# Reordering the loads and stores of a recurrence that runs beside an MLP, and a separate place for one chunk's exponentials

**Profile.** The page is one execution under the profiler, slowest core; times in us unless marked ns, Lnnn a source line. Parts: engine busy times, 40 slices in busy tenths (PEclk is TensorE's granted clock), DMA queues, the critical chain, the costliest instruction groups (busy, mean ns, idle before and its releaser), DMA issues.

```text
span 591.9 us, 8947 instructions
## 1 busy us (share of the span) xinstructions
PE 582.1 (98%) x3662; PEld 529.2 (89%) x3662; DVE 226.3 (38%) x453; ACT 200.8 (34%) x396; POOL 124.7 (21%) x96
## 2 busy tenths in 40 slices
PE   8999999999999999999999999999999999999997
PEld 7899998888998888899999999999999999999997
DVE  6667645556545333413131313132313131323222
ACT  5765644456534454511113311113211111111111
POOL 3868233323200244410004400004400000000000
PEclk9999999999999999999999999999999999999999
DMA  6976456555220122210001310001000000001011
GB/s 260 351 257 262 172 130 162 145 151 143 73 53 14 49 99 97 99 50 0 1 1 49 102 46 0 1 1 49 2 0 1 2 0 1 1 0 45 1 44 45
DMA packets 35342, 43.83 MB, mean 74 GB/s; under 512 B 18670, under 2 KB 27878, under 8 KB 35302
## 3 DMA queue, kind: packets, MB, share of 16 engines
q1 hardware_dynamic: 35302, 43.26, 22.7%
HBM read 38.85 MB, written 4.40 MB: 73 GB/s over the span
## 4 chain that ended last, share of the span: by engine, by line
PE 87%; DMA 4%; DVE 3%; SPq 2%; ACT 1%; issue 1%; POOL 1%; DVEq 0%; POOLq 0%; ACTq 0%
PE bank L1146 10%; PE bank L1145 10%; PE bank L1147 10%; PE bank L1197 9%; PE bank L1196 9%; PE bank L1195 9%; PE bank L1149 5%; PE bank L1148 5%; PE bank L1166 3%; PE bank L1168 3%; PE bank L1167 3%; PE bank L994 1%; DMA zb<-z 1%; PE bank L1174 1%; PE bank L1175 1%; PE bank L980 1%
## 5 line engine op out<-in xcount | busy, mean ns | idle before, releaser
L957 DVE SCALAR_TENSOR_TENSOR g_lo<-bank,g_hi 128x512 fp32r<-128x512 f32 x96 | 66.4, 692 | 253.4 <-ACT g_hi L694 253.4
L694 ACT ACTIVATE g_hi<-bank 128x512 fp32r<-128x512 f32 x96 | 57.5, 599 | 269.8 <-PE bank L1149 269.7
L1197 PE MATMUL bank<-w_all,g_lo 128*128 128x320 f32 x384 | 118.7, 309 | 0.0
L1196 PE MATMUL bank<-w_all,g_hi 128*128 128x320 f32 x384 | 118.5, 309 | 0.0
L1146 PE MATMUL bank<-x_lo,w_all 128*128 128x512 f32 (+2 forms) x318 | 118.2, 372 | 0.0
L1195 PE MATMUL bank<-w_all,g_hi 128*128 128x320 f32 x384 | 118.2, 308 | 0.0
L1145 PE MATMUL bank<-x_hi,w_all 128*128 128x512 f32 (+2 forms) x318 | 117.9, 371 | 0.0
L1147 PE MATMUL bank<-x_hi,w_all 128*128 128x512 f32 (+2 forms) x318 | 117.0, 368 | 0.0
L489 POOL TENSOR_TENSOR w_all<-w_raw,w_all 128x1408 fp32r<-128x1408 f32 x16 | 51.7, 3234 | 193.5 <-ACT w_all L577 193.5
L1195 PEld LDWEIGHTS bank<-w_all,g_hi 128*128 128x128 f32 x384 | 72.1, 188 | 3.7
L1196 PEld LDWEIGHTS bank<-w_all,g_hi 128*128 128x128 f32 x384 | 72.1, 188 | 3.7
(11 more groups left out here) (135 smaller groups left out, 648.6 us busy)
## 6 DMA issues: line engine op xcount, KB each, us to landing
w_raw<-in_w SPq DMA_DIRECT2D x24, 704.0 KB, 4.2
feat<-in_feat SPq DMA_DIRECT2D x12, 512.0 KB, 4.9
tok<-in_tok SPq DMA_DIRECT2D x12, 484.0 KB, 5.7
zb<-z SPq DMA_DIRECT2D x10, 512.0 KB, 4.6
out<-arena SPq DMA_DIRECT2D x12, 160.0 KB, 1.9
spare<-xg SPq DMA_DIRECT2D x7, 256.0 KB, 2.7
fb<-f SPq DMA_DIRECT2D x14, 80.0 KB
xg<-feat SPq DMA_DIRECT2D x14, 80.0 KB
```

What stands on the lines that cost most here:

```text
L694: A(g_hi[:, b, 0:N], h_ps[b][:, 0:N], ACT.Relu).then_inc(ghi_ready, 1)
L957: V.scalar_tensor_tensor(g_lo[:, b, 0:N], h_ps[b][:, 0:N], 0.0, g_hi[:, b, 0:N].bitcast(F32), ALU.max, ALU.subtract).then_inc(g_ready, 1)
L1196: mm(out, g_hi[:, b, t], low_w, start=False, stop=False)
L1197: last = mm(out, g_lo[:, b, t], high_w, start=False, stop=stop)
```

**Starting point.**

| | before |
|---|---|
| Time, median of 3 runs | 596.14 us (592.88 to 597.72) |
| Profiled execution | 593.63 us, span 591.9 us |
| TensorE busy | 582.1 us (98%) |
| VectorE, ScalarE, GpSimd busy | 226.3, 200.8, 124.7 us |
| Granted TensorE clock | full in all slices |
| DMA busy share, 15 to 30 us | 0.91 |

**Task.**

```python
for t in range(S):
    m_new = np.maximum(f_gate[:, :, t] + m, i_gate[:, :, t])
    f_stab = np.exp(f_gate[:, :, t] + m - m_new); i_stab = np.exp(i_gate[:, :, t] - m_new); m = m_new
    C = f_stab[..., None, None] * C + i_stab[..., None, None] * np.einsum('bhd,bhe->bhde', vt, kt)
    n = f_stab[..., None] * n + i_stab[..., None] * kt
    h_tilde = np.einsum('bhde,bhe->bhd', C, qt); nq = np.einsum('bhd,bhd->bh', n, qt)[..., None]
    y[:, :, t] = sigmoid(o_gate[:, :, t]) * h_tilde / np.maximum(np.abs(nq), 1.0)
# x: y as (1536, 320)
h = x @ w_in; x = (h - np.tanh(h)) @ w_out          # w_in 320 x 2048
p = domain_probs / (domain_probs.sum(-1, keepdims=True) + 1e-09)
out = sum(p[:, e:e+1] * (np.maximum(x @ w1[e], 0) @ w2[e]) for e in range(4))   # w1[e] 320 x 1024
```

**Modification.** In the loop over the chunks from 5 on, the sync engine issues the stabilizers' load of chunk n + 2 and the state weights' load of chunk n + 1 before it waits for the sums of chunk n. The two stores of the divisors and the two of the sums follow, then the divisors' read by token; the loads of features and tokens come next, and the factors' stores and the read back of the rows come last. At the head, chunk 1's exponentials are written into the buffer of chunk 2's features, where chunk 0's place was reused before; that feature load now waits until the scores of chunks 0 and 1 are weighted, and stands behind other loads. ScalarE makes the exponentials of chunk 1 before the weights, VectorE makes the maximum for the decays before the scores, GpSimd makes the subtraction for them, and TensorE's idle-filling matmuls are placed otherwise (2, 1, 2 become 0, 4, 2).

```diff
+        def first_work(n, q):
+
+            return dwork[:, q, :] if n == 0 else feat[:, BATCH, q * QUAD * CH:(q + 1) * QUAD * CH]
...
             sp.wait_ge(z_out, 16)
             load_z(2)
-            load_feat(2)
             load_tok(2)
             load_z(3)
             sp.dma_start(probs[:, :, :], probs_d).then_inc(probs_in, 16)
+            sp.wait_ge(p_done, 2 * BATCH)
+            load_feat(2)
             load_piece(3)
...
-            def divisors_by_token(n):
+            def sums_by_token(n):
 
                 sp.wait_ge(sums_out, n - FEAT + 1)
                 for q in range(2):
                     sp.dma_start(nq_d[n:n + 1, :, q, :], sums_of(n, q)[HD:HDE, :, :]).then_inc(nq_out, 16)
+                for q in range(2):
+                    sp.dma_start(xg_d[n, :, q, :, 0, :].rearrange("j d t -> d j t"), sums_of(n, q)[0:HD, :, :])\
+                      .then_inc(rows_out_d, 16)
                 sp.wait_ge(nq_out, 32 * (n - FEAT + 1))
                 sp.dma_start(dn, bass.AP(nq_d.tensor, n * HEADS * CH, [[1, CH], [CH, HEADS]]),
                              allow_slow_non_contiguous=True).then_inc(nq_in, 16)
-
-            def rows_by_feature(n):
-                for q in range(2):
-                    sp.dma_start(xg_d[n, :, q, :, 0, :].rearrange("j d t -> d j t"), sums_of(n, q)[0:HD, :, :])\
-                      .then_inc(rows_out_d, 16)
...
             for n in range(FEAT, STEPS):
-                divisors_by_token(n)
-                rows_by_feature(n)
+
                 if n + 2 < STEPS:
                     sp.wait_ge(exp_done, 2 * n + 2)
                     load_z(n + 2)
                 if n + 1 < STEPS:
                     sp.wait_ge(q_scaled, n - FEAT + 1)
                     load_f(n + 1)
-                factors_by_feature(n)
+                sums_by_token(n)
                 if n + RING < STEPS:
+                    sp.wait_ge(rows_out_d, 32 * (n - FEAT + 1))
                     load_feat(n + RING)
                 if n > FEAT and n + RING - 1 < STEPS:
                     sp.wait_ge(x_gated, n - FEAT)
                     load_tok(n + RING - 1)
+                factors_by_feature(n)
...
             for n in range(BATCH):
                 for q in range(2):
                     cut_first(n, q)
+
+            pool.wait_ge(high_ready, 1)
+            G.tensor_tensor(decay[:, 0:ROWS], before[:, 0:ROWS], high[:, 0:ROWS], ALU.subtract).then_inc(decay_ready, 1)
...
                 act.wait_ge(e_ready, 2 * q + n + 1)
-                after(act, p_done, 2 * n + q - 1)
-                A(dwork[:, q, :], bank_[:, :], ACT.Exp).then_inc(exp_done, 1)
+                A(first_work(n, q), bank_[:, :], ACT.Exp).then_inc(exp_done, 1)
...
             first_exps(0, 1, bank[1])
+            first_exps(1, 0, a_ps)
+            first_exps(1, 1, b_ps)
             act.wait_ge(z_rows, 1)
...
-            first_exps(1, 0, a_ps)
-            first_exps(1, 1, b_ps)
             gate(0)
...
             def decays():
 
-                chain.done(V.tensor_tensor(high[:, 0:ROWS], before[:, 0:ROWS], tops[:, 0:ROWS], ALU.max))
-                chain.wait()
-                V.tensor_tensor(decay[:, 0:ROWS], before[:, 0:ROWS], high[:, 0:ROWS], ALU.subtract).then_inc(decay_ready, 1)
+                dve.wait_ge(z_rows, 1)
+                V.tensor_tensor(high[:, 0:ROWS], before[:, 0:ROWS], tops[:, 0:ROWS], ALU.max).then_inc(high_ready, 1)
...
             stabilizers()
+            decays()
             dve.wait_ge(no_state, 1)
             scores(0, 0, up_ps[0])
             scores(0, 1, up_ps[1])
-            decays()
             scores(1, 0, bank[0])
...
             intra(0, c_ps)
-            keep_warm(2, bank[3])
             intra(1, up_ps[0])
             turn(0, c_ps)
             weigh_columns()
-            keep_warm(1, bank[3])
+            keep_warm(4, bank[3])
             turn(1, up_ps[0])
```

More of the change, by code:

```diff
@@ L215, in mlstm_mlp_experts @@
         weigh_done = sem("weigh_done")
+        high_ready = sem("high_ready")
         decay_ready = sem("decay_ready")
@@ L507, in cut_first @@
                 pool.wait_ge(exp_done, 2 * n + q + 1)
-                later_only(dwork[:, q, :].rearrange("p (j t) -> p j t", t=CH), 0.0, QUAD).then_inc(first_cut, 1)
+                later_only(first_work(n, q).rearrange("p (j t) -> p j t", t=CH), 0.0, QUAD).then_inc(first_cut, 1)
             def cut_z(n):
@@ L741, in scores @@
                 after(dve, sums_ready, n - 1)
-                V.tensor_tensor(pwork[:, n % 2, q, :], bank_[:, :], dwork[:, q, :], ALU.mult).then_inc(p_done, 1)
+                V.tensor_tensor(pwork[:, n % 2, q, :], bank_[:, :], first_work(n, q) if n < BATCH else dwork[:, q, :],
+                                ALU.mult).then_inc(p_done, 1)
             tops = bank[4][:, 0:P]
```

**Forecast.** TensorE, busy 98% of the span, was taken to bound the kernel, leaving only its idle time to win. 596.1 - 3.7 (waits for the scaled queries) - 0.3 (head) = 592.1 us, between 589.0 and 596.3.

**After the run.** The kernel now needs 1.2% less time.

| | before | after |
|---|---|---|
| Time, median | 595.58 us (592.88 to 597.72, 4 runs) | 588.35 us (588.26 to 588.52, 4 runs) |
| Profiled execution | 593.63 us | 588.26 us |
| Span | 591.9 us | 586.5 us |
| TensorE idle in the span | 9.8 us | 5.9 us |

The ratio is 0.988, with a 95% interval of 0.984 to 0.992. Two differences have to be told apart: 5.4 us between the two profiled executions (593.63 and 588.26 us), and 7.2 us between the medians. The times after lie within 0.3 us of each other, and those before within 4.8 us.

The account below looks back on a forecast made before the run.

Parts of the forecast that it names:

- the waits: Second half of the recurrence, from chunk 6 on: TensorE's waits for the scaled queries go, minus 3.7 us over four chunks.
- the head: Chunk 1's start: with filler moved and scores earlier, VectorE's 0.40 us idle before chunk 1's rows goes, minus 0.3 us.
- the 98%: Whole span: TensorE is busy 98% of it, so only its idle time can be won back, barring new waits.
- moving this one load forward is enough: Loop: stabilizers' load goes out over 5 us sooner against 0.86 us needed; everything behind it on GpSimd has time to spare.
- The way to the other side: Loop: moved feature and token loads crowd DMA queues, factors late, TensorE waits about 1.5 us at seven chunks: about 599 us.
- The later feature load of chunk 2: Head: chunk 2's features asked for about 2 us later, its scores some 9 us behind; nothing counted.

**Why the prediction was wrong.**

The prediction was 592.1 us, 4.0 us under the 596.1 us that it started from; the kernel takes 588.35 us. The main cause of the gain was named rightly: TensorE waited at chunks 6 to 10 for the scaled queries, because the sync engine issued the stabilizers' load behind the divisors' round trip and the rows' stores. With the sync engine's new loop alone the kernel took 589.02 us (ratio 0.989), and the distance between two products with the state fell from 15.8 to 16.3 us to 14.8 us, in which no wait of TensorE shows. The size was wrong, in two places: the waits were put at 3.7 us where they measured 4.88, and the sum started from 596.1 us where the execution whose waits it took off had 593.63. The base makes 2.5 us of the miss, the waits 1.2 and the head, forecast 0.3 us and measured 0.46, 0.2: 3.9 us, against a miss of 3.8.

**The loss of one wait was taken from its idle time.** The prediction took off 3.7 us, the idle time that the chain of waits shows over four chunks. Aligned by the same matmul, the two profiled executions part by 4.88 us at chunks 5 to 11. At the product with the state of 113.34 us the profile shows 0.86 us idle, and the distance to the product before it lost 1.09. This is the last matmul ahead of that wait in the kernel before:

```profile
112.14 0.34 PE L1149 MATMUL bank<-x_hi,w_all 128*128 128x384 f32 x1
```

It is shown busy for 0.34 us, but the matmuls ahead of it start 0.17 us apart. The busy time shown covers the start of the wait. So each wait costs 0.2 us or so more than its idle time, and a fifth one, at chunk 6, was so short (0.21 us) that no idle time was shown at all. The Trainium skill, "Perfetto Trace Analysis", section "Identifying the Most-Contended Engine", says that matmul busy time is not a good measure of how close a kernel is to its limit, because pipelined matmuls look smaller in the trace than they are. This trace agrees that busy time misleads, though here it shows too much: 1.2 us of lost time were hidden in the 98%.

**The terms of one execution were taken from the median of three runs.** This is the larger error, 2.5 us. The profiled execution took 593.63 us, and its waits were subtracted from 596.1 us. The kernel before is uneven, 591.2 to 601.4 us, and three or four runs do not give its median: over 73 later runs it is 593.69 us, next to the profiled execution, and by that median the change is worth 5.3 us. So most of the 1.8 us by which the first medians differ more than the profiled executions (7.2 against 5.4) is the small number of runs.

The unevenness has two parts. One lies in the waits themselves: a second execution of the kernel before had distances of 15.79, 16.18, 14.86 and 16.56 us. The other goes with the clock. In 38 of the 73 runs the mean granted clock was 0.999 or more, and they took 591.2 to 593.8 us; in the other 35 it was 0.997 or less, and they took 594.0 to 601.4 us. Two profiles show what lies behind a mean of 0.997: TensorE waited 3.02 us in one and 2.42 us in the other for the scaled queries, and the granted clock went to 0.50 behind it. In the first of them the stabilizers' load had been issued 1.9 us later, counted from the product with the state before, than in the first profiled execution of the kernel before. An estimate of the clock's own share: the 19 runs at 0.997 have a median 2.8 us above that of the first group, and 0.003 of 594 us are 1.8 us; the rest is left to the waits. The ten runs of the kernel after all have 0.999 or more and lie between 588.04 and 588.93 us. Which waits stood behind the lower clock in the runs without a profile is not shown.

**That moving this one load forward is enough was wrong too.** The prediction said that everything behind the load would then have time to spare. With that load alone ahead of the divisors' stores the kernel took 592.0 us (ratio 0.997): at four chunks GpSimd now waited 2.2 to 2.8 us for the state weights, which stood behind the divisors' read. With both loads ahead but the feature and token loads left where they were, it took 597.26 us, slower than before: the divisors' stores went out behind 1.7 MB of loads, VectorE stood up to 3.5 us for the divisors, and TensorE waited 2.3 us at the worst for the scores behind them. Moving the feature and token loads alone, ahead of the factors' stores, gave 591.97 us. All moves together, with the old head, gave 589.02 us. Two moves nearly do: with the stabilizers' load alone put back behind the divisors' read the kernel took 589.36 us, and with the state weights' load alone put back 588.33 us. So the feature and token loads have to be out of the way of the divisors' stores. With that done the early state weights add nothing that could be measured, and the early stabilizers' load takes away the last waits (1.1 us in the one profile without it).

**The way to the other side was half right.** It said that the feature and token loads in their new place would make the factors late on VectorE. The mechanism is real, but it belongs to their old place: there, with the other two loads moved, they stand in front of the next chunk's divisors, and the kernel took nearly 9 us more than the kernel after. In the new place VectorE does not wait for the divisors. Its price does not add up either: 1.5 us at each of seven chunks are 10.5 us, which on top of 592.1 us make 602.6 us and not 599.

**The head was sized rightly, within 0.2 us.** Forecast 0.3 us, measured 0.46 us at the first MLP matmul of the two profiled executions. Single executions scatter, but it holds over more of them: leaving out two that a late token load held up, it starts at 17.49 to 17.71 us in five executions with the new head and at 17.80 to 18.11 us in five with the old one. The two filler matmuls that held chunk 1's first product are the most likely source: with the old fillers put back into the kernel after, the first MLP matmul stood at 18.14 us, though the earlier exponentials were there, and the median was 0.45 us higher (588.87 against 588.42, six runs each, which overlap). The fillers moved alone, in the kernel before, brought chunk 1's turn 0.34 us nearer to its first scores, but the first MLP matmul stood at 18.01 us. So the share of the fillers by themselves is not shown. The later feature load of chunk 2 held nothing up, as forecast.

**What stays open.** Issuing the stabilizers' load 0.8 us later changed the time by a ratio of 1.0017 (0.9981 to 1.0054), not by the 4 us or more that a one to one loss at five chunks would give. One reading fits the starts: the sync engine's waits form a chain over two chunks, from the product with the state of chunk 6 (81.65 us) over the factors' stores (93.92), the divisors' stores (100.57) and the stabilizers' load (106.15) to the product of chunk 8 (113.34), so a delay counts once in two chunks. Other executions with the old order fit it: with the feature and token loads alone ahead of the factors' stores the distances were 14.85, 14.86, 15.67, 14.84 and 16.04 us, and with this load 0.8 us later 14.99, 16.54, 14.93, 17.44 and 17.04 us, the last with the lower clock in it. No run was made to test it, and 2 us lie inside the scatter of that kernel.

**What to carry to other kernels.**

Where one engine issues all transfers in order, read its program as a chain: a load is not late because it takes long but because of the landing that the issuer waits for ahead of it, and moving one transfer forward pushes back all those behind it. Price a move by aligning the same instruction in time over a whole period, not by the idle time shown, and compare the period with the busy engine's work in it (here 15.9 against 14.8 us). If the times of a kernel scatter by several microseconds, its profile is one draw and so is the median of a few runs: take the profiled execution's own time as the base of the sum, and look at the mean granted clock of each run. Here it splits the runs into two groups, 3.4 us apart by their medians, and with the waits gone the slower one did not occur in ten runs.

**What the runs showed of the hardware.**

A wait of 3.02 us of TensorE, which ended at 146.56 us, was followed by a granted clock of 0.85, 0.50 and 0.80 in the three stretches of 2 us from 146 to 152 us (0.50 is 1.2 GHz). This cost 1.4 us on top of the wait: laid beside the kernel before, the execution was 1.05 us behind at 146.56 us and 2.49 us behind at 150.62. Behind a wait of 2.42 us, in the kernel with the stabilizers' load issued later, the clock was 0.50 from 132 to 134 us. Three waits of 1.7 to 2.3 us in the kernel with the feature and token loads put back left it at 1.00, and so did all waits of up to 1.5 us at the product with the state. The length of the wait is not all: at the head a token load held TensorE 0.9 us in one execution, and the clock was 0.59 from 14 to 16 us and 0.50 from 16 to 20 us; in another, with other filler matmuls and more scores still to come, a wait of 0.84 us at the same place left it at 1.00. The first of them reached the MLP matmuls 3.4 us later than the kernel after, of which 0.8 us were the late start itself. What decides it was not measured.

The divisors' stores are 2 KB each. The time from their issue to the read that waits for them went with the loads issued in the 3.6 us ahead of them, over the fourteen profiles of this case from chunk 5 on:

| loads just ahead | cases | from the stores' issue to the read, us |
|---|---|---|
| none to 240 KB | 45 | 2.3 to 2.4 |
| 484 KB | 5 | 2.3 to 2.9 |
| 512 KB | 9 | 3.1 to 3.9 |
| 644 or 672 KB | 17 | 3.0 to 4.0 |
| 996 to 1184 KB | 15 | 2.8 to 4.7 |
| about 1.5 or 1.7 MB | 6 | 4.6 to 5.2 |

The time grew with what stood in front of the stores, while their own size was the same in every row.
